# Which engine requests the first two weight tiles, and when the first is split

**Profile.** How to read it: one execution, slowest core, us unless ns; L and a number is a source line. 1 busy time by engine, 2 the same in 40 slices (tenths; PEclk the granted TensorE clock), 3 DMA queues, 4 the chain that set the end, 5 groups by cost and what they waited for, 6 DMA issues and landing times.

```text
span 889.1 us, 16971 instructions
## 1 busy us (share of the span) xinstructions
PE 880.8 (99%) x6848; PEld 754.1 (85%) x6848; DVE 545.6 (61%) x748; ACT 364.2 (41%) x593; POOL 270.5 (30%) x304
## 2 busy tenths in 40 slices
PE   8999999999999999999999999999999999999998
PEld 7788888888888888888888888998888999888998
DVE  8678656555555555433645687764778765677532
ACT  4534333333233333334434554344454344455332
POOL 7356322223222231020003444342253332342041
PEclk9999999999999999999999999999999999999999
DMA  9987536635355241023005121125122023120013
GB/s 153 183 147 145 95 48 126 95 69 94 53 82 104 29 72 55 1 72 124 1 1 178 54 71 45 36 63 178 54 72 63 19 65 105 54 71 22 14 46 81
DMA packets 184028, 67.57 MB, mean 76 GB/s; under 512 B 148493, under 2 KB 182414, under 8 KB 183950
## 3 DMA queue, kind: packets, MB, share of 16 engines
q1 hardware_dynamic: 176496, 61.18, 31.2%
q10 hardware_dynamic: 7454, 5.31, 2.5%
HBM read 52.69 MB, written 9.44 MB: 70 GB/s over the span
## 4 chain that ended last, share of the span: by engine, by line
PE 96%; DVE 1%; POOL 1%; issue 1%; ACT 0%; ACTq 0%; DMA 0%; DVEq 0%; POOLq 0%
PE banks L856 21%; PE banks L988 10%; PE banks L986 10%; PE banks L987 10%; PE banks L883 8%; PE banks L884 7%; PE banks L887 7%; PE banks L1034 6%; PE banks L1040 6%; PE banks L1035 6%; PE banks L774 1%; PE banks L750 1%; PE banks L787 1%; PE banks L720 1%; PE banks L797 1%
## 5 line engine op out<-in xcount | busy, mean ns | idle before, releaser
L856 PE MATMUL banks<-xT,weights 128*128 128x512 f32 x864 | 211.7, 390 | 0.8 <-DVE weights L412 0.8
L856 PEld LDWEIGHTS banks<-xT,weights 128*128 128x128 f32 x864 | 161.8, 188 | 34.8 <-DVE weights L412 1.3
L1574 DVE TENSOR_TENSOR partial<-banks,partial 128x512 f32<-128x512 f32 x144 | 98.5, 690 | 77.7 <-PE banks L988 77.3
L1239 ACT ACTIVATE partial<-banks 128x512 f32<-128x512 f32 x144 | 86.2, 599 | 132.7 <-PE banks L988 129.0
L1436 DVE TENSOR_TENSOR g_lo<-banks,g_hi 128x512 fp32r<-128x512 f32 x94 | 65.0, 692 | 115.1 <-ACT g_hi L1100 115.0
L1100 ACT ACTIVATE g_hi<-banks 128x512 fp32r<-128x512 f32 x94 | 56.4, 600 | 147.6 <-PE banks L887 108.3
L883 PE MATMUL banks<-g_hi,weights 128*128 128x512 f32 x288 | 114.8, 399 | 0.0
L884 PE MATMUL banks<-g_hi,weights 128*128 128x512 f32 x288 | 112.2, 390 | 0.0
L986 PE MATMUL banks<-x_parts,factor_slots 128*128 128x512 f32 x264 | 102.7, 389 | 0.0
L988 PE MATMUL banks<-x_parts,factor_slots 128*128 128x512 f32 x264 | 102.7, 389 | 0.0
L987 PE MATMUL banks<-x_parts,factor_slots 128*128 128x512 f32 x264 | 102.7, 389 | 0.0
(11 more groups left out here) (146 smaller groups left out, 1461.4 us busy)
## 6 DMA issues: line engine op xcount, KB each, us to landing
stage<-in_moe_w_a SPq DMA_DIRECT2D x18, 384.0 KB, 3.3
stage<-in_moe_w_b SPq DMA_DIRECT2D x18, 384.0 KB, 3.2
out_raws<-in_moe_w_out SPq DMA_DIRECT2D x36, 192.0 KB, 2.4
rkv<-in_v SPq DMA_DIRECT2D x24, 192.0 KB, 4.4
x_dram<-stage SPq DMA_DIRECT2D x6, 768.0 KB, 3.5
xT<-x_dram SPq DMA_DIRECT2D x6, 768.0 KB, 5.9
xT<-y_pad SPq DMA_DIRECT2D x22, 144.0 KB, 2.8
stage<-in_moe_w_out ACTq DMA_DIRECT2D x13, 192.0 KB, 3.8
```

The costliest lines, as they stand in the source:

```text
L856: return nc.tensor.matmul(hid[f % 2][:, :], w_part(kt), xT[:, q, x_part, kt, :], start=start, stop=stop)
L1239: nc.scalar.activation(partial[:, q % 2, to, :], round_banks[q % 2][at][:, :], ACT.Copy)\
L1574: nc.vector.tensor_tensor(part, round_banks[q % 2][at][:, :], part, ALU.add).then_inc(summed, 1)
```

**Old kernel.**

| | before |
|---|---|
| median of 3 runs | 891.04 us (889.24 to 892.57) |
| the profiled execution's own time / its span | 890.83 us / 889.1 us |
| TensorE busy | 880.8 us (99%) |
| VectorE busy | 545.6 us (61%) |
| ScalarE busy | 364.2 us (41%) |
| GpSimd busy | 270.5 us (30%) |
| mean granted TensorE clock | 1.00 |
| TensorE busy, 20 to 23 us | 1.75 of 3.00 us |
| TensorE busy, 23 to 27 us | 3.69 of 4.00 us |
| TensorE busy, 33 to 42 us | 8.17 of 9.00 us |
| TensorE busy, 42 to 200 us | 158.0 of 158.0 us |

**Reference program.**

```python
# r, k, v: (4, 8, 768, 48); w, u: (8, 48)
for t in range(S):
    cur = einsum('bhd,bhe->bhde', u * k[t], v[t])
    y[t] = einsum('bhd,bhde->bhe', r[t], state + cur)
    state = w * state + einsum('bhd,bhe->bhde', k[t], v[t])
x = y in rows of 384                      # (3072, 384)
x = relu(x @ w_in) ** 2 @ w_down          # w_in (384, 2048), w_down (2048, 384)
out = ((x @ w_a) * (x @ w_b)) @ w_out     # w_a, w_b (384, 1536), w_out (1536, 384)
```

**Modification.** The request for weight tile 0 moves from SyncE, where it stood ahead of the copies of y (`repack`), to ScalarE, between the two first states. The request for tile 1 moves from ScalarE to SyncE, behind those copies and ahead of tiles 2 and 3. The hi split of tile 0 moves on ScalarE from before `take_y(2)` to behind `take_y(3)`.

```diff
@@ SyncE
                 load_rk(sp, e, 1, k, k_loaded)
                 load_rk(sp, e, 0, r, r_loaded)
                 load_v(sp, e)
-            load_weights(sp, 0)
             repack(sp, 0)
-            for i in range(2, STAGES + 1):
+            for i in range(1, STAGES + 1):
                 load_weights(sp, i)
 
             sp.wait_ge(y_mixed, UNITS)
@@ ScalarE
             for e in range(2):
                 take_y(e)
-            for e in range(2):
-                first_state(e)
-            split_hi(act, 0)
-            load_weights(act, 1)
+            first_state(0)
+            load_weights(act, 0)
+            first_state(1)
             take_y(2)
             take_y(3)
+            split_hi(act, 0)
             for e in FIRST_X:
                 (x_hi if e < 2 else first_x_hi)(e)
             split_hi(act, 1)
```

**Outcome.** The changed kernel took 891.66 us (median of 22 runs, 889.91 to 894.19); the kernel before, timed beside it, took 889.74 us (22 runs, 889.12 to 892.57).

A forecast was written before the change was run, and what follows sets the result against it. A first-block chain of splits, state sums, decay and squares was taken to bound the start of TensorE's dense work; tile 0's 0.4 us, overlapping tile 1's up to 0.7, was taken as 0.5: 891.5 us, range 889.5 to 893.3.

The forecast's parts named there:

- The place: Start of TensorE's dense work: TensorE is busy 880.8 of 889.1 us, so a first-block change can only move that start.
- a delay before 27.70 us: Ahead of VectorE's split of the second weight tile at 27.70: should reach TensorE's wait, until 40.58, almost undiminished.
- The sign: Whole kernel: slower, since a gain needs the chain between engines to shorten and nothing on it does; faster by over 0.5%: 0.03.
- the sum: Whole kernel: 0.4 to 0.7 us later, taken as 0.5.
- the one on tile 1: SyncE's queue: tile 1 takes tile 2's old place, from 22.22, and may be up to 0.7 us later than needed.
- tile 0's share: Tile 0's split on ScalarE and VectorE: its VectorE half ends near 26.1, so all later splits inherit some 0.4 us.
- SyncE's queue being freed a little by the earlier copies: SyncE's queue: the earlier copy-out of y frees it a little and pays some of the delay back; no size given.
- 5.3 us to land: Tile 0's last piece on ScalarE's queue: sent near 19.0, landing at 24.3, as ScalarE's requests for the lower weights took.

**Why the prediction was right, and where it was not.**

**The place was right.** The prediction said that TensorE is dense from the first block on, so that only the chain of splits, states and squares ahead of it can move the end, and that a delay before 27.70 us arrives almost undiminished. In eleven traces the time from tile 4's first matmul to the end is 848.4 to 848.7 us; the whole loss lies ahead of it. But no delay came before 27.70: VectorE split the second tile at 27.50, against 27.70 and 27.49 in the two traces of the kernel before. The delay came behind that.

**The sign was right, the sum too small.** It put the loss at 0.4 to 0.7 us; measured are 1.6 us by the ratio (1.0018) and 1.9 by the medians, and 1.25 us between two traces that agree up to the x parts. That the predicted 891.5 us lay so close to the measured 891.66 is luck: it started from 891.04 us, the median of three runs, 1.3 us above the 889.74 of 22 runs, and this made up for the loss left out.

**The main cause is tile 1's request on SyncE's queue.** It stands behind the copies of y, and everything behind it comes about one tile later. With tile 1's request alone moved to SyncE, and tile 0's request and split left in place, the kernel took 891.86 us against 889.58 (ratio 1.0021, 1.0009 to 1.0033): the whole loss. So this request alone is enough for it, though not the only thing that costs, as is said below. Two things come late through it, and how they share the loss is not shown:
- *Tile 2.* Its last piece was asked for at 25.25 and landed at 29.5, ScalarE stood 2.04 us for it, and the stretch from ScalarE's hi part of unit 2's x to VectorE's sum of the fourth state grew from 5.82 to 6.48 us. That lateness lengthens this stretch is shown from both sides: with tile 2 sent by ScalarE, or with all but 4 of the 128 rows of w_down left out of tiles 1 and 2, the stretch is 5.7 us; with tile 2 sent behind tile 3 it is 8.02 us and the kernel about 1.2 us slower still (ratio 1.0031 against 1.0018). But none of the four variants of the changed kernel in which tile 2 was split at once behind tile 1 got the time back: their ratios are 1.0013 to 1.0020.
- *The inputs of units 4 and 5.* k of unit 4, the first of the next block, was asked for at 28.43 instead of 25.88 and 26.46 in the traces of the kernel before, and r of that unit at 30.54 instead of 27.98 and 28.56. GpSimd's products with them fall beside VectorE's links of the chain. The first of these cost VectorE about as much in all three traces: 0.8 us on a square here (1.51 instead of 0.68), 0.7 and 0.9 us on a split (1.70) and a lo part (1.55) before. The difference is in the split of tile 4, beside a later product: 1.68 us here, 1.41 and 1.18 before. Against the trace with 1.18 that is 0.50 of the 0.59 us lost from the fourth state to tile 4's matmul. No run moved these requests alone, so it is read from traces, not shown. The changed kernel with tiles 1 and 2 light, whose tile 2 was on time, had a ratio of 1.0015 (1.0006 to 1.0024), against 1.0005 (0.9993 to 1.0018) for the same omission in the kernel before. That points to something besides tile 2, but the intervals overlap.

**The step that failed** is the one on tile 1. The prediction took tile 1 as the tile that might be late, by up to 0.7 us, let that overlap with tile 0's share, and counted on SyncE's queue being freed a little by the earlier copies. Tile 1 was split from 26.62, hardly waiting, and SyncE reached its request at 21.91, no earlier than it had reached tile 2 before (22.22 and 21.80). Moving tile 1 pushed tile 2 and all of SyncE's later requests back by one place, and those were not followed.

**Tile 0 was not the cost that the sum was made of.** Its last piece was given 5.3 us to land, at 24.3, an end of its split near 25.1 and 0.4 us for all that follows. The 5.3 us was a median over three requests, of which the one at this place had taken 3.1; tile 0's took 4.4 from 18.11 and landed near 22.5. Its hi split ran from 23.66 to 24.49, and VectorE began the x parts 0.62 us behind ScalarE's, against 0.52 in the kernel before: 0.1 us. The late split has another effect, unforeseen: tile 3 takes tile 0's slot and waits for its lo part. With that split alone moved, SyncE stood from 24.5 to 25.55, k of unit 4 was asked for 1.2 to 1.8 us later, and the kernel took 890.63 us against 889.58 (ratio 1.0017, with a wide interval of 1.0002 to 1.0031). That the one is the price of the other is argued, for that kernel's trace shows no loss up to tile 4's matmul. In the changed kernel SyncE gets to tile 3 at 25.72, when the slot is just free, so the two delays of the queue overlap rather than add. That would fit the ratios of the two parts alone, 1.0021 and 1.0017, beside 1.0018 together.

**Two delays hid each other.** Tile 2 came 2 us later than its split could have run (29.50 against 27.5, behind tile 1's), yet the fourth state only 0.66. With VectorE idle, GpSimd's decay took 0.84 us instead of the 1.48 that it takes beside a split.

**What stays open.** The parts of the loss are not separated in the medians. The traces of the kernel before (890.83 and 890.37 us) are both slower than its usual execution, near 889.7 us; in both, GpSimd's product for unit 4 struck VectorE. If the usual execution escapes that, since its k comes early enough, it would look like the kernel before with light tiles, which had 8.81 us from the fourth state to tile 4's matmul. An estimate from these rows: x parts at 24.8, 5.7 us to the fourth state and 8.8 us from there put tile 4's matmul at 39.3 and the execution at about 889.6 us. Of the 2.1 us to the changed kernel's trace, 1.3 would then lie behind the fourth state and 0.8 ahead of it, so the late inputs would cost more than tile 2. That is argued; no trace of such an execution exists. Putting tile 1 back ahead of the copies, with ScalarE's part as changed, did not give the time back either (891.42 us against 890.17, ratio 1.0013). In its trace TensorE stood 1.78 us at 20 us and ran at half its clock after it, and tile 3's request waited until 27.43 for tile 0's split; which of these costs a usual execution is open.

**What to carry to other kernels.**

A request that moves to an in-order DMA queue delays every request behind it. Follow each of them to the compute that waits for it, and not only the tile that moved; the later inputs of another stage may count as well. When a staging slot is reused, moving the split of one tile later also moves the request for the tile that takes its slot, and all that stands behind that request. And where two engines slow each other, a transfer that comes a microsecond later can lengthen an operation that never waited for it.

**What the runs showed of the hardware.**

**VectorE and GpSimd lengthen each other, and the one that starts first keeps its time.** GpSimd's 128x384 product at 34.57 took 1.11 us (1.02 elsewhere; VectorE's split of tile 3 was just ending), and the square that VectorE began at 34.72 took 1.51 us instead of 0.68. In the second trace of the kernel before both began almost together:

```profile
32.45 1.02 POOL L623 TENSOR_TENSOR rku<-rkv,u_rows 128x384 f32<-128x384 f32 x1 [1.97 <-DMA rkv<-in_k]
32.47 1.55 DVE L1436 TENSOR_TENSOR g_lo<-g_raw,g_hi 128x512 fp32r<-128x512 f32 x1 [0.70 <-ACT g_hi L1100]
```

0.02 us later than GpSimd, VectorE took 1.55 us for what takes 0.69 alone. The other way round, VectorE's split at 28.83 came first and kept its 0.95 us, and GpSimd's decay at 29.00 took 1.48 instead of 0.84. The Trainium skill's page "SBUF — State Buffer", section "Who interferes with whom", says that a VectorE instruction with two SBUF inputs contends with a GpSimd instruction that reads SBUF, and that issue order decides who blocks. The traces agree: each time it was the later one that was lengthened.

**TensorE stands near 20 us in every trace, and for how long differs between executions.** It stood 0.41 us in two traces, 0.63, 0.88 and 0.91 us in three, 1.25 us in three, and 1.54, 1.55 and 1.78 us in three. The kernel before had 1.25 and 0.91 us in its two traces, and two kernels with the same requests up to there 0.88 and 1.54, so the order of the requests alone doesn't set it. The profile gives no releaser. One packet of the instruction queue came near it: at 17.5 to 18 us in the two traces with 0.41 us, at 18 to 18.5 in those with 0.63 to 0.91 and one with 1.25, at 18.5 to 19 in another with 1.25, and at 19 to 20 in the four others, with 1.25 to 1.78 us. That points to the fetch of instructions, but no run tested it. After stands of up to 1.25 us the granted clock stayed at 1.00, and so it did after 1.54 us, where tile 2 was sent behind tile 3. After 1.55 us (tile 2 from ScalarE) and 1.78 us (tile 1 ahead of the copies) it was 0.50, the lower level, for two microseconds or more. So the length of the stand alone doesn't tell what the clock does.
